# Turning the first layer's values outside TensorE: 32x32 blocks on VectorE, blocks carried between partition groups by DMA

## What was changed

Of the 144 units, the last one of each block (the last two of the last block) are still turned by TensorE; in them the copy writes the new layout. The tiles of all other units are transposed by VectorE in 32x32 blocks into one of two staging buffers. That leaves each 32x32 block turned but in its old partition group; twelve transfers per unit, issued by SyncE in two halves behind the w1 loads, carry the blocks of the other groups to their place, and GpSimd copies the four that stay. `parts` now runs for each pair of units, its right operand read in runs of 32 elements, with its place in the program set by `PARTS_AT`. The hidden values go round five PSUM banks in place of three, a unit turned by TensorE is turned into the bank of its own tile, and the ring has 36 slots in place of 38.

```diff
     PIECES = 2
     LOW = FB * EARLY_UNITS + DK * TURNED_EARLY
-    SLOTS_H = 38
-    TURNED = COLS + 1
-    G_AT = [5, 9, 17, 25]
+    SLOTS_H = 36
+    FIRST_SLOT = 24
+    BANKS = 5
+    STAGED = 2
+    MOVED_AT = [4, 5, 2, 3]
+    QP = P // COLS
+    MOVES = COLS * (COLS - 1)
+    PAIRS_H = UNITS // 2
+    PARTS_AT = [4 * r + 8 for r in range(PAIRS_H - 1)] + [BLOCKS[0] * UNITS + 1]
+    MOVE_BEHIND = 8
+    G_AT = [5, 8, 16, 24]
...
+    def by_turning(v):
+
+        b, u = v // UNITS, v % UNITS
+        return u >= (UNITS - 1 if b + 1 < NB else UNITS - 2)
+
...
-        h_ps = [ring[0][:, 0, :], ring[0][:, 1, :], ring[1][:, 0, :]]
+        h_ps = [ring[0][:, 0, :], ring[0][:, 1, :], ring[1][:, 0, :], ring[2][:, 0, :], ring[2][:, 1, :]]
...
+            def move(v, half):
+
+                if half == 0:
+                    sp.wait_ge(staged_made, tiles_staged(BLOCKS[0] * v + 1))
+                    if v >= len(MOVED_AT):
+                        sp.wait_ge(z_made, pairs_made(v - len(MOVED_AT)))
+                for a in (2 * half, 2 * half + 1):
+                    for c in range(COLS):
+                        if c != a:
+                            sp.dma_start(moved_place(v)[QP * c:QP * (c + 1), a, :], staged(v)[QP * a:QP * (a + 1), c, :]).then_inc(moved[v % len(MOVED_AT)], 16)
+
             sp.wait_ge(spare_in, 16 * len(spare))
             EARLY_AT = [PIECES * UNITS * (NB - 1) + n for n in (6, 10, 14, 18)]
             C_OUT_AT = [PIECES * UNITS * (b + 1) + 16 for b in range(NB - 2)]
             for p in range(RAWS, W1_PIECES):
                 load_w1(p)
+                if p >= MOVE_BEHIND and not by_turning((p - MOVE_BEHIND) // 2):
+                    move((p - MOVE_BEHIND) // 2, p % 2)
...
-                if n >= 3:
-                    pe.wait_ge(h_kept, n - 2)
+                if n >= BANKS:
+                    pe.wait_ge(h_kept, n - BANKS + 1)
+                    if by_turning(tile_unit(n - BANKS)):
+                        pe.wait_ge(t_kept, tiles_turned(n - BANKS))
+                elif n >= 3:
+                    pe.wait_ge(w2_phi_kept, QUADS)
...
             def turn(n):
-                if n < 2:
-                    pe.wait_ge(w2_phi_kept, QUADS)
-                else:
-                    pe.wait_ge(t_kept, n - 1)
                 pe.wait_ge(h_kept, n + 1)
                 for j in range(FB):
-                    last = pe.transpose(t_ps[n % 2][:, j * P:(j + 1) * P], h_slot(n)[:, j * P:(j + 1) * P], ident[:, :])
+                    last = pe.transpose(h_ps[n % BANKS][:, j * P:(j + 1) * P], h_slot(n)[:, j * P:(j + 1) * P], ident[:, :])
                 last.then_inc(t_made, 1)
 
-            def parts(b, quad):
-
-                m = BLOCKS[b] * P
-                units = range(COLS * quad, COLS * (quad + 1))
-                if quad == 0 and b >= 1:
+            def parts(b, pair):
+
+                if pair == 0 and b >= 1:
                     pe.wait_ge(z_kept, b)
-                for u in units:
-                    pe.wait_ge(t_kept, unit_tiles(b, u))
+                for u in (2 * pair, 2 * pair + 1):
+                    v = global_unit(b, u)
+                    if by_turning(v):
+                        pe.wait_ge(t_kept, tiles_turned(BLOCKS[b] * v + 1))
+                    else:
+                        pe.wait_ge(moved[v % len(MOVED_AT)], 16 * MOVES * place_uses(v))
+                        pe.wait_ge(stayed, units_moved(v))
+                    by_block = moved_place(v).rearrange("p a (t j i) -> p j t a i", t=TMAX, j=FB)
                     for j in range(FB):
-                        last = pe.matmul(z_ps[SLOTS * j:SLOTS * (j + 1), 0:m], w2_phi[:, u, j, :], h_t[:, global_unit(b, u) % TURNED, j, 0:m],
+                        last = pe.matmul(z_ps[SLOTS * j:SLOTS * (j + 1), 0:BT].rearrange("p (t a i) -> p t a i", t=TMAX, a=COLS), w2_phi[:, u, j, :], by_block[:, j, :, :, :],
                                          start=(u == 0), stop=(u == UNITS - 1))
                 last.then_inc(z_made, 1)
 
...
-                if n >= 1:
+                if n >= 1 and by_turning(tile_unit(n - 1)):
                     turn(n - 1)
                 b, u, i = place_of(n)
                 at = n - N0[b]
-                if n >= 2:
-                    pb, pu, pi = place_of(n - 2)
-                    if pu % COLS == COLS - 1 and pi == BLOCKS[pb] - 1:
-                        parts(pb, pu // COLS)
+                if at in PARTS_AT:
+                    parts(b, PARTS_AT.index(at))
+                if b >= 1 and at + UNITS * BLOCKS[b] in PARTS_AT:
+                    parts(b - 1, PARTS_AT.index(at + UNITS * BLOCKS[b]))
...
-                dve.wait_ge(t_made, n + 1)
-                if v >= TURNED and i == 0:
-                    dve.wait_ge(z_made, (v - TURNED) // COLS + 1)
-                dve.tensor_copy(h_t[:, v % TURNED, :, i * P:(i + 1) * P], t_ps[n % 2][:, :].rearrange("p (j n) -> p j n", j=FB)).then_inc(t_kept, 1)
+                dve.wait_ge(t_made, tiles_turned(n))
+                if i == 0:
+                    dve.wait_ge(z_made, pairs_made(v - len(MOVED_AT)))
+                dve.tensor_copy(moved_place(v)[:, :, i * P:(i + 1) * P].rearrange("p a (j i) -> p j a i", j=FB),
+                                h_ps[n % BANKS][:, :].rearrange("p (j a i) -> p j a i", j=FB, a=COLS)).then_inc(t_kept, 1)
+
+            def turn_blocks(n):
+
+                b, u, i = place_of(n)
+                v = global_unit(b, u)
+                dve.wait_ge(h_kept, n + 1)
+                was = staged_before(v)
+                if i == 0 and was is not None:
+                    dve.wait_ge(moved[was % len(MOVED_AT)], 16 * MOVES * place_uses(was))
+                    dve.wait_ge(stayed, units_moved(was))
+                dve.transpose(staged(v)[:, :, i * P:(i + 1) * P].rearrange("p c (j i) -> p c j i", j=FB),
+                              h_slot(n).rearrange("p (j c i) -> p c j i", j=FB, c=COLS)).then_inc(staged_made, 1)
+
+            def put_down(n):
+                if by_turning(tile_unit(n)):
+                    keep_turned(n)
+                else:
+                    turn_blocks(n)
 
...
-            for b in range(NB):
+            def split_x_low(b):
                 for i in range(BLOCKS[b]):
                     pool.wait_ge(x_high, T0[b] + i + 1)
                     for batch, s, rows, o in tokens_of((T0[b] + i) * P, P):
                         at = slice(i * P + o, i * P + o + rows)
                         last = pool.tensor_tensor(x_lo[:, :, at], xraw[:, batch * DK:(batch + 1) * DK, s:s + rows], x_hi[:, :, at].bitcast(F32), ALU.subtract)
                     last.then_inc(x_low, 1)
-            pool.wait_ge(z_made, QUADS * NB)
+
+            def stay(v):
+
+                pool.wait_ge(staged_made, tiles_staged(BLOCKS[0] * v + 1))
+                if v >= len(MOVED_AT):
+                    pool.wait_ge(z_made, pairs_made(v - len(MOVED_AT)))
+                for a in range(COLS):
+                    last = pool.tensor_copy(moved_place(v)[QP * a:QP * (a + 1), a, :], staged(v)[QP * a:QP * (a + 1), a, :])
+                last.then_inc(stayed, 1)
+
+            split_x_low(0)
+            for v in range(UNITS * NB):
+                if not by_turning(v):
+                    stay(v)
+                if v % UNITS == UNITS - 1 and v // UNITS + 1 < NB:
+                    pool.wait_ge(stayed, units_moved(v))
+                    split_x_low(v // UNITS + 1)
+            pool.wait_ge(z_made, PAIRS_H * NB)
```

More of the change, by code:

```diff
@@ L692, in global_unit, with tile_unit, tiles_turned, tiles_staged @@
         return UNITS * b + u
+    def by_turning(v):
+        b, u = v // UNITS, v % UNITS
+        return u >= (UNITS - 1 if b + 1 < NB else UNITS - 2)
+    def tile_unit(n):
+        b, u, _ = place_of(n)
+        return global_unit(b, u)
+    def tiles_turned(n):
+        return sum(1 for t in range(n + 1) if by_turning(tile_unit(t)))
+    def tiles_staged(n):
+        return n + 1 - tiles_turned(n)
+    def place_uses(v):
+        return sum(1 for x in range(v + 1) if x % len(MOVED_AT) == v % len(MOVED_AT) and not by_turning(x))
+    def units_moved(v):
+        return sum(1 for x in range(v + 1) if not by_turning(x))
+    def staged_before(v):
+        was = [x for x in range(v) if x % STAGED == v % STAGED and not by_turning(x)]
+        return was[-1] if was else None
+    def pairs_made(v):
+        return PAIRS_H * (v // UNITS) + v % UNITS // 2 + 1
     def quad_before(n):
@@ L711, in mixtures @@
         w1_lo = [sb(f"w1_lo{i}", [P, DK, FW], F32R) for i in range(2)]
-        h_t = sb("h_t", [P, TURNED, FB, BT])
+        h_t = sb("h_t", [P, STAGED + len(MOVED_AT), FB, BT])
         w2_phi = sb("w2_phi", [P, UNITS, FB, SLOTS])
@@ L747, in mixtures @@
         TURNED_W2 = len(w2_t)
-        wp_sb = hring[:, 8, :]
+        wp_sb = h_t[:, 5, 0:2, :].rearrange("p j n -> p (j n)")
         ones = d_t[:, 0:P]
@@ L752, in mixtures, with slot_of, staged, moved_place @@
```

(87 more changed lines are left out.)

## The program it belongs to

```python
P = exp(x @ w_gate - max); 8 rounds of row and column normalisation
out = 0
for e in range(8):                       # w1: (8, 512, 1024), w2: (8, 1024, 512)
    h = maximum(x @ w1[e], 0.0)
    out += P[:, e:e + 1] * (h @ w2[e])
logits = out @ phi                       # phi: (512, 32)
d = softmax(logits, over tokens); slot_input = d.T @ out
... slots through the second mixture's experts; result = softmax(logits, over slots) @ slot_out
```

## Baseline

| | before |
|---|---|
| median of 3 runs | 1734.15 us (1733.41 to 1735.55) |
| span of the profiled execution | 1731.6 us |
| PE busy | 1701.5 us (98%) |
| PE weight loads | 1312.5 us (76%) |
| DVE busy | 995.9 us (58%) |
| ACT busy | 774.5 us (45%) |
| POOL busy | 417.8 us (24%) |
| hardware DMA queue | 158240 packets, 258.37 MB, 44.3% of 16 engines |
| chain that ended last | PE 67%, of it L1156 (hidden) 47%, L1166 (turn) 7%, L1178 (parts) 4%, L1213 (product) 4% |

### Its profile

One profiled execution on the slowest core, in us unless ns is written; L12 is line 12 of the kernel. 1 busy time (PEld: TensorE's weight loads), 2 busy tenths in 40 slices (PEclk: granted clock), 3 DMA queues, 4 the chain that ended last, 5 costly groups with the idle time before them and its releaser, 6 DMA issues.

```text
span 1731.6 us, 32143 instructions
## 1 busy us (share of the span) xinstructions
PE 1701.5 (98%) x13421; PEld 1312.5 (76%) x13421; DVE 995.9 (58%) x1275; ACT 774.5 (45%) x1150; POOL 417.8 (24%) x319
## 2 busy tenths in 40 slices
PE   9999999999999999999999999999999999999967
PEld 7888888888867877777777777777777777777535
DVE  6777777777754555555555555565555555555301
ACT  4455444444456444444444444454444444444101
POOL 4888888888810000000000000000000000000000
PEclk9999999999999999999999999999999999999998
DMA  9631322222035444443443434344444434464998
GB/s 285 164 83 43 83 43 70 56 45 54 15 127 204 157 149 143 146 148 136 146 149 132 151 134 149 135 146 137 147 146 137 152 132 150 159 217 145 409 428 362
DMA packets 158383, 260.42 MB, mean 150 GB/s; under 512 B 46672, under 2 KB 66000, under 8 KB 154064
## 3 DMA queue, kind: packets, MB, share of 16 engines
q1 hardware_dynamic: 158240, 258.37, 44.3%
HBM read 252.71 MB, written 10.88 MB: 152 GB/s over the span
## 4 chain that ended last, share of the span: by engine, by line
PE 67%; DMA 3%; DVE 0%; ACT 0%; issue 0%; SPq 0%
PE ring L1156 47%; PE ring L1166 7%; PE ring L1178 4%; PE ring L1213 4%; DMA wring<-in_moe_w_dram 3%; PE ring L1068 1%; PE ring L1079 1%; PE ring L1274 1%; PE ring L1352 0%; PE ring L1189 0%; ACT hring L1377 0%; PE ring L1297 0%; PE ring L1329 0%; PE ring L1205 0%; PE ring L1191 0%; PE ring L1324 0%
## 5 line engine op out<-in xcount | busy, mean ns | idle before, releaser
L1156 PE MATMUL ring<-w_hi,x_split 128*128 128x512 f32 x2304 | 791.4, 405 | 0.0
L1156 PEld LDWEIGHTS ring<-w_hi,x_split 128*128 128x128 f32 x2304 | 433.2, 188 | 111.3 <-issue 25.5
L1156 PE MATMUL ring<-w_lo,x_split 128*128 128x512 f32 x1152 | 450.4, 391 | 0.0
L1476 DVE TENSOR_TENSOR w_lo<-w_raw,w_hi 128x1024 fp32r<-128x1024 f32 x288 | 356.7, 1239 | 149.3 <-ACT w_hi L1370 149.3
L1416 ACT ACTIVATE wring<-ring,pw 128x512 f32<-128x512 f32 x218 | 149.8, 687 | 419.9 <-PE ring L1156 419.9
L1518 DVE COPY h_t<-ring 128x512 f32<-128x512 f32 x288 | 199.2, 692 | 235.5 <-PE ring L1166 235.5
L613 POOL TENSOR_TENSOR acc<-acc,pt 128x576 f32<-128x576 f32 x210 | 297.3, 1416 | 28.1
L1370 ACT ACTIVATE w_hi<-w_raw 128x1024 fp32r<-128x1024 f32 x288 | 302.1, 1049 | 0.0
L1648 POOL TENSOR_TENSOR x_split<-xraw,x_split 128x512 fp32r<-128x512 f32 (+1 forms) x20 | 23.5, 1183 | 971.9 <-ACT x_split L1362 971.9
L535 DVE TENSOR_REDUCE neg_part<-ring 116x2 f32<-116x768 f32 (+1 forms) x240 | 229.4, 958 | 44.3 <-PE ring L316 24.9
L1156 PEld LDWEIGHTS ring<-w_lo,x_split 128*128 128x128 f32 x1152 | 217.8, 189 | 37.8
(11 more groups left out here) (208 smaller groups left out, 1667.0 us busy)
## 6 DMA issues: line engine op xcount, KB each, us to landing
w_raw<-in_moe_w_dram SPq DMA_DIRECT2D x288, 512.0 KB, 3.6
wring<-in_moe_w_dram SPq DMA_DIRECT2D x18, 1024.0 KB, 7.4
wring<-in_moe_w_dram SPq DMA_DIRECT2D x6, 2048.0 KB, 14.9
xraw<-in_moe_w_dram SPq DMA_DIRECT2D x6, 2048.0 KB, 19.6
q_raw<-in_q_dram SPq DMA_DIRECT2D x32, 288.0 KB, 5.7
v_raw<-in_v_dram SPq DMA_DIRECT2D x16, 576.0 KB, 4.6
k_raw<-in_k_dram SPq DMA_DIRECT2D x30, 288.0 KB, 7.2
hring<-in_moe_w_dram SPq DMA_DIRECT2D x3, 2048.0 KB, 22.4
```

The source lines that it names most:

```text
L1156: last = pe.matmul(h_ps[n % 3][:, :], a[:, k, toks], w[:, k, :], start=(k == 0 and m == 0), stop=(k == DK - 1 and m == 2))
L1476: dve.tensor_tensor(w1_lo[v % 2][:, 2 * c:2 * c + 2, :], w1_raw[:, 2 * (p % RAWS):2 * (p % RAWS) + 2, :], w1_hi[v % 2][:, 2 * c:2 * c + 2, ...
```

## Measured

The edit cost 14.2% of the run time.

| | before | after |
|---|---|---|
| median | 1734.8 us (1733.4 to 1735.6) | 1980.4 us (1979.1 to 1983.8) |
| ratio | | 1.142, 95% interval 1.140 to 1.144 |
| span of the profiled execution | 1731.6 us | 1979.1 us |

What follows compares the result with a forecast made beforehand. TensorE was taken to bound the expert loop: 118 us of transposes removed would give 1616 us, and 20 us of slip against the staging loop, level with it at 6.55 us a unit, made 1636 us, range 1610 to 1710.

Steps and rivals of the forecast that it cites:

- Transposes taken from TensorE: Expert loop: 268 of 288 tiles' transposes leave TensorE's path, 118 us; TensorE alone then needs 6.5 us a unit, kernel 1616.
- VectorE's block turn about as long as the copy: On VectorE, a block transpose replaces the copy of 0.69 us a tile at about that size; VectorE still has idle time.
- GpSimd's copies lie off the path: In the expert loop, the copies GpSimd makes were taken to lie off the path; no time was given for them.
- A move's issue at 0.35 us: On the queue that issues the weights: 128-row issues took 0.46 us each; moves with a quarter of the rows, 0.35.
- a loop of 7 issues: Within the staging loop, the queue's part: 0.33 us for the load's issue and 6 x 0.35 = 2.1 us for moves.
- The counter-case: Issues cost 0.46 us whatever their size, moves land in 2.4; loop 7.6 us against 7.35, near 1770 us; slower 0.16.
- The loop through the staging buffer as the limit: Load issue, six moves, landing, VectorE's turn and split, handovers: 6.55 us a unit, level with TensorE; slip 20 us in all.

## Afterwards

### Why the prediction was wrong

The forecast was 1636 us from 1734; the kernel takes 1980 us. The main cause: the change puts 14 issues a unit on SyncE's queue, 12 of them from SBUF to SBUF, and these take 8.75 us a unit back to back, where TensorE needs about 6.5 us and the whole kernel before took 7.35. Without the moves the changed kernel took 1656.5 us. The kernel before with the same transfers added in five of its nine blocks, and no engine waiting for them, went from 1734 to 1856 us; its blocks with them took 144.7 us in place of 119.4, as long as those of the changed kernel (145.0), while the queue itself waited for almost nothing (1.0 us in 579).

- **Transposes taken from TensorE, 268 x 0.44 = 118 us, to a floor of 1616 us.** Right. With half of the moves issued by ScalarE, the moves issued earlier and GpSimd's low halves of the tokens made ahead of its last copies, the kernel took 1629.8 us with TensorE busy 98%, and a block of the loop took 106.7 us where the same sum gives 106.2.
- **VectorE's block turn about as long as the copy.** Right: 0.705 us against 0.69.
- **GpSimd's copies lie off the path.** Wrong at the blocks' starts. GpSimd makes the low halves of the next block's tokens (the rest that the split in two parts leaves) behind the last unit's copies, and TensorE waited 47.8 us for them over eight blocks. Making the first of them earlier gave 20 us in the kernel without moves and 34 us in the one with half of the moves on GpSimd.
- **A move's issue at 0.35 us, because it has a quarter of the rows of a 0.46 us issue.** This is the step that failed. The trace of before had no SBUF-to-SBUF transfer, and I scaled by rows. Measured, an issue from SBUF to SBUF takes 0.61 us whatever its rows and bytes (32 rows of 1 KB, 32 of 256 B, 128 of 256 B, 32 rows of 4 KB), and 0.465 us from device memory; with the rows cut to a quarter the kernel still took 1978.3 us. The weight load behind a move also took 0.58 us, where the forecast had 0.33 and the kernel before shows 0.37.
- **The queue was seen only inside a loop of 7 issues, never as a sum.** The second half of the same step. Even with my own 0.35, nobody had added up 14 issues and set them beside the 6.5 us; at 0.46 they come to 6.4, at 0.61 and 0.58 to 8.5. With the measured issues, 15 units of 8.75 us and two loads more are 132 us a block, over the 119.4 of the kernel before; about 9 us more a block are the queue's own waits at the block's start, which no term of the forecast had. The counter-case, an issue of 0.46 us whatever its size, was priced at 1770 us and fell short for the same reason.
- **The loop through the staging buffer as the limit (a load, six moves and their landing, VectorE's next turn and split).** Real, but hidden while the queue was full: issuing the moves one weight load earlier gave 37 us there (1943.4 us), and 60 us once half of the moves had another issuer (1721.6 to 1661.5 us).
- **TensorE's clock.** Not in the forecast. In the expert loop the granted clock averaged 0.92 after the change and 1.00 before, and a product of the hidden layer took 416 ns in the mean, against 405. It is not shown that this adds to the loss: in the kernel before with the moves added, blocks of the same length ran at 0.95 with the queue full, and there the queue set the pace whatever the clock.

The Trainium skill, page "DMA: Bandwidth & Descriptors", section "Issuing engines are not separate DMA queues", says that issuing from several engines saves only the sequencer's time to start a transfer, usually small beside the transfer. Here it was not small: 0.61 us of issue for a move that lands in 2.3 us, and giving six of the twelve to GpSimd took the kernel from 1980.4 to 1755.8 us.

Open: why an issue with both ends in SBUF is longer than one with an end in memory. The last 14 us above 1616 are about what the rest of the change costs: with TensorE turning all but 18 tiles the kernel took 1742.5 us, 16 us above what 18 tiles fewer would give (an estimate), and 7 of them are the shares by pairs (76.9 against 69.6 us).

### What to carry to other kernels

Add up the issues on each queue per step of the loop and set the sum beside the busiest engine; many small on-chip transfers fill the issuing queue long before they fill the DMA engines (52% busy here). If the sum is over, give part of the issues to an engine with idle time, and only then look at where in the programs they stand: where a buffer is free only when its transfer has landed, issuing one step earlier was worth 37 to 217 us. Before an idle engine gets new work, look for the rare thing that it does on the path, such as what it makes once a block.

### What the runs showed of the hardware beyond that

- The length of an issue depended on the ends of the transfer and not on its size: back to back 0.61 us SBUF to SBUF for 8 KB to 128 KB and 0.465 us from memory to SBUF, 0.41 us for 512 KB from SBUF to memory, and 0.37 us for a weight load on a queue that had been idle.
- It depended also on the issue ahead of it. In the changed kernel a move took 0.59 us behind another move and 0.51 us behind a weight load (medians), and a weight load 0.58 us behind a move. The same 128 KB copy from SBUF to memory took 0.47 us in the kernel before, behind a weight load, and 0.58 us in the changed one, behind a move.
- ScalarE's queue issued while ScalarE computed: 6 x 0.61 us of issues and 3.5 us of work are 7.2 us, and a unit took 6.7 us (106.7 / 16) with TensorE busy 98%. On GpSimd an issue is in the engine's own row and took 0.50 us; its copies waited behind it.
